# Attention value products with swapped operands and 64 ones columns, row sums inverted by Ln and Exp on ScalarE

## The diff under test

The value products are turned round: `v_sb`, now 128 columns wide with 64 columns of v and 64 of ones, is stationary, and `probsT` moves past it in pieces of up to 288 columns. The output lands with features on 64 partitions and the row sum repeated on the other 64; which half is which alternates with the head. The output takes two banks. ScalarE takes `Ln` of the sums and `Exp` of the negated result (`take_den`), and VectorE multiplies into `xT` directly. `x_nat`, its transpositions, `take_xT` and the two last rounds of the pipeline are gone. The memset of `v_sb` and the stores of zeros stand later.

```diff
-VW = DH + 2
+VW = 2 * DH
...
-        o_ps = ps6[:, 0:QT * VW].rearrange("p (t d) -> p t d", d=VW)
-        maxT_ps, xT_ps = ps7, ps7
+        o_ps = banks[:, 3072:4096].rearrange("p (a n) -> p a n", a=2)[:, :, 0:HALF]
+        maxT_ps = ps7[:, 512 - P:512]
...
+        def own(h):
+            return slice(h % 2 * DH, h % 2 * DH + DH)
+        def rest(h):
+            return own(h + 1)
...
-            def take_xT(r):
...
+            def take_den(h):
+                act.wait_ge(s_o, h + 1)
+                act.wait_ge(s_shift, min(h + 3, HEADS))
+                wait(act, s_xT_sb, h)
+                act.activation(den[own(h), :, :], o_ps[rest(h), :, :], ACT.Ln, bias=tiny[rest(h), :]).then_inc(s_den, 1)
+                act.wait_ge(s_den, h + 1)
+                act.activation(den[own(h), :, :], den[own(h), :, :], ACT.Exp, scale=-1.0).then_inc(s_inv, 1)
...
-            for r in range(-1, HEADS + 2):
+            for r in range(-1, HEADS):
                 if r + 3 < HEADS:
                     round_k(r + 3)
                     round_q(r + 3)
                 if r + 1 < HEADS:
                     for g in range(3):
                         exp(r + 1, g)
-                if r >= 2:
-                    take_xT(r)
+                if 0 <= r < HEADS:
+                    take_den(r)
                 if r + 3 < HEADS:
                     round_q_again(r + 3)
...
             def norm(h):
-                dve.wait_ge(s_o, h + 1)
-                dve.tensor_scalar_add(den[:, :], o_ps[:, :, DH], 1e-9).then_inc(s_den, 1)
-                dve.wait_ge(s_den, h + 1)
-                dve.reciprocal(inv[:, :], den[:, :]).then_inc(s_inv, 1)
                 dve.wait_ge(s_inv, h + 1)
-                at = h % 2 * DH
-                dve.tensor_tensor(x_nat[:, h // 2 % 2, :, at:at + DH], o_ps[:, :, 0:DH],
-                                  inv[:, :, None].to_broadcast([P, QT, DH]), ALU.mult).then_inc(s_o_sb, 1)
+                at = h // HPB * SEQ
+                dve.tensor_tensor(xT[own(h), at:at + SEQ, h % HPB // 2].rearrange("p (a n) -> p a n", a=2),
+                                  o_ps[own(h), :, :], den[own(h), :, :], ALU.mult).then_inc(s_xT_sb, 1)
...
             for r in range(-2, HEADS + 1):
-                if r >= 1:
-                    norm(r - 1)
+                for n in range(QT):
+                    if r + 2 < HEADS:
+                        row_max(r + 2, n)
+                    if n == 1 and r >= 1:
+                        norm(r - 1)
                 if r + 2 < HEADS:
-                    for n in range(QT):
-                        row_max(r + 2, n)
                     columns(r + 2)
                     shift(r + 2)
...
-            def weigh(h, i):
-                q = item_q[i]
-                for t in range(i + 1):
-                    at = PT_AT[t] + (i - t) * P
-                    last = mm(o_ps[0:q, i, :], probsT[:, h % 2, at:at + q], v_sb[:, h % SLOTS, t, :],
-                              start=t == 0, stop=t == i)
...
-            def transpose_x(r):
...
+            def weigh(h, a, t):
+                q0, end = max(t * P, a * HALF), a * HALF + HALF
+                at = PT_AT[t] + q0 - t * P
+                return mm(o_ps[:, a, q0 - a * HALF:HALF], v_sb[:, h % SLOTS, t, :], probsT[:, h % 2, at:at + end - q0],
+                          start=t == 0, stop=t == (2, QT - 1)[a])
...
-            for r in range(-2, HEADS + 2):
+            for r in range(-2, HEADS):
...
-                wait(pe, s_o_sb, min(r, HEADS))
-                if r >= 2:
-                    transpose_x(r)
+                wait(pe, s_xT_sb, min(r, HEADS))
                 if c:
-                    for i in range(3):
-                        weigh(r, i)
+                    for t in range(QT):
+                        weigh(r, 1, t)
                 if a:
                     transpose_max(r + 2)
                 if c:
-                    for i in range(3, QT):
-                        weigh(r, i)
+                    for t in range(3):
+                        last = weigh(r, 0, t)
+                    last.then_inc(s_o, 1)
```

More of the change, by code:

```diff
@@ L110, in build @@
         ones = sb("ones", [P, P], BF16)
+        tiny = sb("tiny", [P, 1], FP32)
         iota_e = sb("iota_e", [P, NE], FP32)
@@ L131, in build @@
             v_sb = sb("v_sb", [P, SLOTS, QT, VW], FP32, tmp)
-            x_nat = sb("x_nat", [P, 2, QT, P], FP32, tmp)
             neg_max = sb("neg_max", [P, 2, QT], FP32, tmp)
             max_cols = sb("max_cols", [P, 2, K_COL], FP32, tmp)
-            inv = sb("inv", [P, QT], FP32, tmp)
-            den = sb("den", [P, QT], FP32, tmp)
         with ExitStack() as tmp:
@@ L195, in build @@
         hT_hi = sb("hT_hi", [P, EFF], FP32R)
+        den = h_sb[:, 0:SEQ].rearrange("p (a n) -> p a n", a=2)
         with ExitStack() as tmp:
@@ L241, in build @@
         s_inv = sem("s_inv")
-        s_o_sb = sem("s_o_sb")
-        s_xT = sem("s_xT")
+        s_v_ones = sem("s_v_ones")
         s_xT_sb = sem("s_xT_sb")
@@ L327, in load_v @@
             def load_v(h, s):
-                sp.dma_start(v_sb[:, s, 0:4, 0:DH],
+                sp.dma_start(v_sb[:, s, 0:4, own(s)],
                              v[h:h + 1, 0:4 * P, :].rearrange("a (t p) d -> p (a t) d", p=P)).then_inc(s_v[s], 16)
-                sp.dma_start(v_sb[0:SEQ - 4 * P, s, 4, 0:DH],
+                sp.dma_start(v_sb[0:SEQ - 4 * P, s, 4, own(s)],
                              v[h:h + 1, 4 * P:SEQ, :].rearrange("a s d -> (a s) d")).then_inc(s_v[s], 16)
@@ L339, in _ @@
             load_qk(1, 1)
-            sp.wait_ge(s_zero, 9)
+            sp.wait_ge(s_v_ones, 4)
             for h in range(SLOTS - 1):
@@ L357, in _ @@
                 if h == 3:
+                    sp.wait_ge(s_zero, 7)
                     sp.dma_start(out[TOK:TOK + P, :], zeros[:, 0:DM]).then_inc(s_yzero, 16)
-                if h < ZEROED:
-                    at = (YT - h) * P
+                if 3 <= h < ZEROED + 3:
+                    at = (YT + 3 - h) * P
                     sp.dma_start(y_packed[at:at + P, :], zeros[:, 0:DM]).then_inc(s_yzero, 16)
@@ L473, in _ @@
             low_parts(1)
-            pool.wait_ge(s_zero, 9)
+            pool.wait_ge(s_zero, 7)
             for h in range(2, HEADS):
@@ L494, in _ @@
                 if c == 10:
-                    pool.wait_ge(s_xT_sb, 2 * PAIRS)
+                    pool.wait_ge(s_xT_sb, HEADS)
                 split_chunk(1, c)
@@ L577, in exp @@
                     act.activation(probsT[:, h % 2, at:at + 512], colT_ps[g], ACT.Exp, scale=0.125).then_inc(s_exp, 1)
-            def take_xT(r):
[L581 to L586, removed]
+            def take_den(h):
[5 more added lines that the diff above has]
+                act.activation(den[own(h), :, :], den[own(h), :, :], ACT.Exp, scale=-1.0).then_inc(s_inv, 1)
+            act.wait_ge(s_v_ones, 1)
             act.preload_act_table_set("natural_log_exp_and_others")
@@ L654, in _ @@
             group(0, False)
+            act.wait_ge(s_xT_sb, HEADS)
             with act.Fori(1, GROUPS) as g:
@@ L741, in _ @@
                 dve.sem_inc(s, FIRST)
+            dve.memset(tiny[:, :], 1e-9).then_inc(s_v_ones, 1)
             dve.memset(max_cols[:, :, :], 0.0).then_inc(s_zero, 1)
@@ L747, in _ @@
             dve.memset(k_two[0:DH, :, SEQ:].bitcast(FP32), 0.0).then_inc(s_zero, 1)
-            dve.memset(v_sb[:, :, :, :], 1.0).then_inc(s_zero, 1)
-            dve.wait_ge(s_zero, 7)
-            dve.memset(v_sb[SEQ - 4 * P:P, :, 4, 0:DH], 0.0).then_inc(s_zero, 1)
             dve.memset(zeros[:, :], 0.0).then_inc(s_zero, 1)
@@ L785, in norm @@
             def norm(h):
-                dve.wait_ge(s_o, h + 1)
-                dve.tensor_scalar_add(den[:, :], o_ps[:, :, DH], 1e-9).then_inc(s_den, 1)
-                dve.wait_ge(s_den, h + 1)
-                dve.reciprocal(inv[:, :], den[:, :]).then_inc(s_inv, 1)
                 dve.wait_ge(s_inv, h + 1)
-                at = h % 2 * DH
-                dve.tensor_tensor(x_nat[:, h // 2 % 2, :, at:at + DH], o_ps[:, :, 0:DH],
-                                  inv[:, :, None].to_broadcast([P, QT, DH]), ALU.mult).then_inc(s_o_sb, 1)
+                at = h // HPB * SEQ
+                dve.tensor_tensor(xT[own(h), at:at + SEQ, h % HPB // 2].rearrange("p (a n) -> p a n", a=2),
+                                  o_ps[own(h), :, :], den[own(h), :, :], ALU.mult).then_inc(s_xT_sb, 1)
+            dve.memset(v_sb[:, :, :, :], 1.0).then_inc(s_v_ones, 1)
+            dve.wait_ge(s_v_ones, 2)
+            for n in range(2):
+                dve.memset(v_sb[SEQ - 4 * P:P, n::2, 4, own(n)], 0.0).then_inc(s_v_ones, 1)
             dve.wait_ge(s_aux_sb, 4)
@@ L945, in _ @@
             group(0, False)
+            dve.wait_ge(s_xT_sb, HEADS)
             with dve.Fori(1, GROUPS) as g:
@@ L1090, in transpose_max @@
                 pe.wait_ge(s_max_cols, h + 1)
-                wait(pe, s_xT_sb, h - 3)
```

(17 more changed lines are left out.)

## The program it belongs to

```python
# q, k, v: (4, 8, 576, 64) float32
scores = scale * np.matmul(q, k.transpose(0, 1, 3, 2))
mask = block_i >= block_j                       # blocks of 64 positions
scores = np.where(mask, scores, -1000000000.0)
scores = scores - np.max(scores, axis=-1, keepdims=True)
attn = np.exp(scores)
attn = attn / (np.sum(attn, axis=-1, keepdims=True) + 1e-09)
attn_out = np.matmul(attn, v)
...
x = attn_out.transpose(0, 2, 1, 3).reshape(2304, 512)
h = x @ w_in                                    # 512 x 2048
x = (np.maximum(h, 0) + np.log1p(np.exp(-np.abs(h)))) @ w_out
# then a noisy top-2 router and 8 experts: relu(x @ w1[e]) @ w2[e], weighted sum
```

## Where the time went without the edit

| what | value |
|---|---|
| time, median of 3 | 1254.3 us |
| the profiled execution: time, span | 1257.55 us, 1255.8 us |
| TensorE (PE) busy over the span | 1192.1 us, 95% |
| TensorE busy from 100 to 220 us | 40.00 of every 40 us, granted clock 1.00 |
| ScalarE (ACT) busy from 100 to 140 us | 22.95 of 40 us |
| VectorE (DVE) busy from 100 to 140 us | 25.29 of 40 us |
| chain that ended last | PE 87%, DMA 5%, DVE 3%, issue 2% |

### One profiled run, no edit

One profiled execution on the slowest core, in us unless ns is written; L12 is line 12 of the kernel. 1 busy time (PEld: TensorE's weight loads), 2 busy tenths in 40 slices (PEclk: granted clock), 3 DMA queues, 4 the chain that ended last, 5 costly groups with the idle time before them and its releaser, 6 DMA issues.

```text
span 1255.8 us, 21346 instructions
## 1 busy us (share of the span) xinstructions
PE 1192.1 (95%) x6587; PEld 1042.8 (83%) x6588; DVE 501.9 (40%) x1102; ACT 450.7 (36%) x820; POOL 498.1 (40%) x498
## 2 busy tenths in 40 slices
PE   5999999989999999999998379999999999999996
PEld 4999999979999989899997258888888888888884
DVE  7566666664444444544556321111111111114510
ACT  4455555533534334343432012222222222222221
POOL 7355445381001010101168759459997000007221
PEclk9899999989999999999999589999999999999998
DMA  6555544230001010100034355148321111118854
GB/s 158 153 147 152 159 115 114 68 134 1 1 1 51 0 51 0 51 0 34 34 117 163 139 171 175 48 170 317 117 101 42 42 42 42 42 44 275 292 105 73
DMA packets 85875, 123.67 MB, mean 98 GB/s; under 512 B 33856, under 2 KB 33856, under 8 KB 85824
## 3 DMA queue, kind: packets, MB, share of 16 engines
q1 hardware_dynamic: 66064, 79.14, 20.0%
q0 software_dynamic: 7520, 21.58, 6.1%
q10 hardware_dynamic: 12240, 22.30, 5.5%
HBM read 88.21 MB, written 34.77 MB: 98 GB/s over the span
## 4 chain that ended last, share of the span: by engine, by line
PE 87%; DMA 5%; DVE 3%; issue 2%; POOL 1%; ACT 0%; ACTq 0%; SPq 0%; DVEq 0%; POOLq 0%
PE ps L1121 7%; PE ps L1272 5%; PE ps L1274 5%; PE ps L1273 5%; PE ps L1179 5%; PE ps L1297 5%; PE ps L1298 5%; PE ps L1296 5%; PE ps L1181 5%; PE ps L1180 5%; PE ps L1195 5%; PE ps L1196 5%; PE ps L1194 5%; DMA out<-y_back,late_tok 4%; PE ps L1085 4%; PE ps L1282 2%
## 5 line engine op out<-in xcount | busy, mean ns | idle before, releaser
L469 POOL TENSOR_TENSOR W<-raw,W 128x512 fp32r<-128x512 f32 x160 | 208.1, 1301 | 13.3
L999 DVE TENSOR_TENSOR hT_lo<-ps,hT_hi 128x512 fp32r<-128x512 f32 x82 | 52.8, 686 | 290.2 <-ACT hT_hi L682 290.2
L487 POOL DMA_INDIRECT x_sorted<-x,rows_of x36 | 36.1, 1004 | 297.3 <-DVE rows_of L888 285.6
L467 POOL TENSOR_SCALAR W<-raw 128x512 fp32r<-128x512 f32 x160 | 101.4, 634 | 96.5 <-DMA raw<-w_all 95.0
L1179 PE MATMUL ps<-x_hi,W 128*128 128x384 f32 x384 | 133.2, 347 | 3.2 <-DVE g_sb L824 3.2
L1272 PE MATMUL ps<-W,xs_hi 128*128 x328 | 132.8, 405 | 3.3 <-DVE xs_lo L993 3.3
L1296 PE MATMUL ps<-W,hT_hi 128*128 x328 | 130.6, 398 | 2.1 <-DVE hT_lo L999 2.1
L620 ACT ACTIVATE h_abs<-ps 128x384 f32<-128x384 f32 x96 | 47.2, 492 | 234.5 <-PE ps L1181 221.1
L1298 PE MATMUL ps<-W,hT_lo 128*128 x328 | 130.7, 398 | 0.0
L1297 PE MATMUL ps<-W,hT_hi 128*128 x328 | 130.6, 398 | 0.0
L1181 PE MATMUL ps<-x_hi,W 128*128 128x384 f32 x384 | 130.5, 340 | 0.0
(11 more groups left out here) (185 smaller groups left out, 2305.4 us busy)
## 6 DMA issues: line engine op xcount, KB each, us to landing
raw<-w_all SPq DMA_DIRECT2D x80, 512.0 KB, 6.2
xs<-x_sorted ACTq DMA_DIRECT2D x41, 256.0 KB, 2.7
y_packed<-y_sb ACTq DMA_DIRECT2D x40, 256.0 KB, 2.1
q_raw<-qT SPq DMA_DIRECT2D x64, 144.0 KB, 3.0
k_raw<-kT SPq DMA_DIRECT2D x64, 144.0 KB, 3.0
y_packed<-zeros SPq DMA_DIRECT2D x19, 256.0 KB, 3.6
out<-y_high SPq DMA_DIRECT2D x18, 256.0 KB, 4.8
v_sb<-v SPq DMA_DIRECT2D x32, 128.0 KB, 2.2
```

Of the source, the lines that this page charges most:

```text
L469: pool.tensor_tensor(W[:, buf, 1, at], raw[buf][c // 2][:, c % 2, :], hi.bitcast(FP32), ALU.subtract).then_inc(s_w, 1)
```

## Measured

New time over old: 1.143, so slower.

The kernel became slower: 1434.2 us (median of four runs, 1429.4 to 1435.0) against 1253.7, a ratio of 1.143 (95% interval 1.140 to 1.146). The profiled execution took 1433.58 us with a span of 1431.8 us, 176.0 us more than before.

What follows compares the result with a forecast made beforehand. The prediction took TensorE to bound attention. To 1253.7 us it added 44 us of net waiting, took off about 2 for two dropped rounds (1296 at full clock), and added 49 for clock falls: 1345 us, between 1285 and 1410.

Steps and rivals of the forecast that it cites:

- What bounds attention: In attention TensorE bounds the kernel: one round takes 7.2 us and leaves it no idle time.
- The ring through ScalarE: Between rounds, the next first score waits behind Ln, Exp and the copy on ScalarE: TensorE stands still 2.2 us.
- The wait net of the work saved: In attention's rounds, 2.2 us of waiting less 0.7 us of TensorE work: 1.5 us in each of 29, 44 us.
- The rival by which the change would not be slower: In attention, value products take 1.9 us, ScalarE's chain under 1.7: 1250 us; chances: faster 0.03, within 0.3% 0.02.
- The clock behind each gap: In attention, gaps of 2.2 us bring clock falls in many rounds: 1.7 us a round, between none and 3, adding 49.
- The two ends: At the end of attention's pipeline, the two dropped rounds give back about 2 us.

## Afterwards

### Why the prediction was wrong

The prediction had the direction and the cause, and missed the size: 1345 us between 1285 and 1410 was forecast, 1434 measured.

**What bounds attention: right.** TensorE was busy for 40.00 of 40 us in the middle of attention before, at full clock, so whatever stops it in a round is paid in every round.

**The ring through ScalarE: right.** The prediction said that the first score of a round would stand behind Ln, Exp and the copy `round_q_again`, 2.2 us in which TensorE had waited for nothing. In the changed kernel the gap is 2.30 us: Ln 0.73, Exp 0.68, the copy 0.68 and the hand-overs. This is the main cause of the outcome: with the copy moved ahead of Ln and Exp and all else of the change kept, the kernel took 1268.2 us instead of 1434.2.

**The wait net of the work saved: nearly right.** Forecast were 1.5 us in each of 29 rounds, 44 us. With products of no use in the gap, so that the clock held at 1.00, a round took 9.21 us against 7.35 before: 1.86 us, 50 us in 27 rounds. TensorE's work in a round fell to 6.9 us, by 0.45 us instead of 0.7. The forecast set 3.3 us of busy time for the old value products, overlapping tails included, against 2.9 us from start to start for the new ones. By busy time alone both cost 3.3 us a head (104.5 us before and 104.6 with the copy moved, in 32 heads); from start to start the new ones took the 2.9 us forecast, but the old ones 3.05, so they gave back 0.15 us instead of 0.4, and the dropped transpositions the forecast 0.3. The rival by which the change would not be slower had the products at 1.9 us and the chain on ScalarE under 1.7; they took 2.9 and 2.3 (the pitch that it names, 0.13 us for 288 columns, would even have given 1.4 us for 3,200).

**The clock behind each gap: the step that failed.** The prediction took "1.7 us a round, an estimate between none and 3, adds 49 us". It measured 3.81 us a round (13.02 with the gap, 9.21 with the gap filled), 103 us in 27 rounds and the largest part of the loss. The estimate came from one fall in the kernel before, counted in one stretch of 8 us: 5 us at half speed from 28 to 36 us. The stretch behind it had a clock of 0.88, so that the fall went on for 1.9 us more:

```profile
30.23 0.32 PE L1092 MATMUL ps<-ident,max_cols 128*106 128x128 f32 x1 [1.79 <-DVE max_cols L776]
36.00:44.00 8.00, 8.00 (x58) 7.53 (x58) 4.51 (x11) 3.93 (x7) 3.31 (x3) 0.88 0.47 147
```

And the falls were put in "many" rounds. They came in every one, and in 22 of 27 the clock stayed at half for some 10 us of a round of 13.6 us. By the division of the span 5.67 us of loss in a round are one third wait and two thirds clock.

**The falls do not need the turned products.** The kernel before, with only such a ring put in (two more copies on ScalarE behind the last value product, ahead of `round_q_again`), took 1368.1 us, with gaps of 2.25 us and a granted clock near 0.8. A round took 11.38 us, 4.03 more than before; less the gap that leaves 1.8 us for the clock, an estimate that is close to the forecast 1.7. The closeness is luck in part, since the clock fell in every round there, for 3.4 us in two of three and 6.8 in the third, and not for 5 us in some. So the price was taken from a fall beside the old products and carried over to the turned ones, where it was 3.81. The remaining 44 us of the rounds are lost where gap and turned products meet, since the clock then comes back after 10.2 us instead of 3.4 or 6.8; the reason stays open.

**The two ends: wrong in sign.** Some 2 us were to come back from the two rounds dropped. The start took 15.4 us more, part of it the same gaps and clock in the first rounds. Part is the memset of `v_sb`, which the change puts later: the loads of v wait for it and those of q and k for head 2 queue behind them (the first copy of head 2 came at 26.93 us, and at 18.73 with the memset put back). Putting it back, with the copy already first, gave 6.5 us (1268.2 to 1261.7). At and behind the end 7.5 us were lost instead of 2 gained, by one profiled execution each. TensorE starts the layer behind attention as the last value product ends, but then waits for VectorE, which first has Ln and Exp to wait for, then the multiplication (1.20 us), and then tables to set up:

```profile
434.86 0.44 PE L1172 MATMUL ps<-x_hi,W 128*128 128x384 f32 x1 [1.84 <-DVE x_lo L805]
443.01 0.69 PE L1172 MATMUL ps<-x_hi,W 128*128 128x384 f32 x1 [5.26 <-DVE g_sb L830]
```

Before, the only idle time of TensorE in the first 30 us of that layer was 0.28 us: VectorE began the tables at 260.68 us, 2 us ahead of the layer's first product, and in the changed kernel at 434.71, 3.7 us after it. How much of the 7.5 us these waits make was not tried alone.

**The gain that stayed away.** With the copy moved ahead of Ln and Exp the saving of TensorE still did not show: rounds took 7.33 us, as long as before, because column scores waited 0.4 us for an exponential that stood behind Ln, Exp and two copies on ScalarE.

### What to carry to other kernels

Before a reduction or a normalization is moved to another engine, write down that engine's order and ask which instruction behind the new one the next round's first work waits for: here two calls in the wrong order cost 166 of 180 us. A gap between rounds on a TensorE that was full is to be priced at the gap plus the half-speed work behind it, and a price taken from one fall must follow the clock until it is back at 1.00. It need not hold beside other products: some 1.8 us a round beside the old ones, 3.8 beside the turned ones. To tell the wait's share from the clock's, fill the gap with products of no use: what comes back is the clock's.

### What was not expected of the hardware

Useless work in a gap paid: 16 products in each of 29 rounds made the changed kernel 113 us faster, since they kept the clock at 1.00.

The length of a gap alone does not tell whether the clock falls. In the kernel with the filled gaps, one gap of 2.85 us at the end of attention, where nothing filled it, left the clock at 1.00 before, in and behind it:

```profile
316.70 3.14 PE L1127 MATMUL ps<-probsT,v_sb 128*128 128x288 f32 x16 [2.85 <-DVE xT L794]
313.00:323.00 10.00, 5.66 (x31) 1.00 1.00 377
```

In the kernel before, the clock fell to 0.50 behind a gap of 1.79 us, and in the changed kernel behind 2.2 to 2.3 us in round after round.

At the start of a trace a granted clock of 1.00 need not have been measured. In the kernel with the copy first the records of the clock begin at 34.5 us, and the windows give 1.00 for what lies ahead of them. Yet one product took 0.44 us there and 0.30 us behind, and 0.44 us is what half speed makes of it: the same product took 0.45 us at 33.54 us in the changed kernel, with 0.50 granted. The lines of the kernel with the copy first:

```profile
33.65 0.44 PE L1115 MATMUL ps<-q_two,k_two 106*128 106x288 f32 x1
40.63 0.30 PE L1115 MATMUL ps<-q_two,k_two 106*128 106x288 f32 x1
```

The Trainium skill, "TensorE: Matmul & The Clock Gate", section "What's actually happening", says that the clock has only two levels; the traces agree, with 0.50 and 1.00 in the half microseconds above and other values only where the change falls inside one.
